# A chunked scan on Trainium2: a full-array matmul whose result is not read ahead of each state step and of the product with the states

## The chip, the cores and the metric

The kernel runs on one core of one Trainium2 chip. The metric is device time in microseconds (us) for one execution, lower is better. A core has TensorE (PE in the profile; its weight loads are listed as PEld), VectorE (DVE), ScalarE (ACT), GpSimd (POOL) and SyncE (SP), which issues the transfers.

## The reference

A recurrence over 768 time steps for 32 heads (4 batches of 8) of width 40, followed by two dense layers. The change lies in the recurrence alone.

```python
def _attn_ref(r, k, v, w, a, b) -> np.ndarray:
    ...
    for t in range(S):
        ...
        y[:, :, t] = np.einsum('bhd,bhde->bhe', rt, state)
        Sa = np.einsum('bhde,bhe->bhd', state, at)
        state_decay = state * wt[:, :, None, :] - np.einsum('bhd,bhe->bhde', Sa, bt)
        state = state_decay + np.einsum('bhd,bhe->bhde', vt, kt)
    return y.astype(np.float32)

def reference(**kwargs):
    ...
    attn_out = _attn_ref(**attn_kwargs)
    B, H, S, D = attn_out.shape
    x = np.ascontiguousarray(attn_out.transpose(0, 2, 1, 3)).reshape(B * S, H * D)
    x = _moe_ref(x=x, **moe_kwargs)
    return _moe2_ref(x=x, **moe2_kwargs)
```

`_moe_ref` multiplies two projections of 320 to 1536 elementwise and projects back; `_moe2_ref` sums four experts of width 1024 with a relu, weighted by normalized probabilities.

## The kernel before

The program has two stages that follow each other: the scan, which ends in the DRAM tensor `xd`, and the dense layers, which read it (`hps`, `ops` and lines from L1069 on).

The scan cuts the 768 steps into 12 chunks of 64 (`CN`, `CK`) and takes two heads at a time, one on partitions 0 to 39 and one on 64 to 103; there are 16 such pairs. Within a chunk the recurrence is turned into products of small matrices and the inverse of a triangular one; between chunks a state of 40x40 is carried. Each pair passes through a front half and a back half, and the program runs the front of pair n together with the back of pair n - 1. This is a turn. The loop (`over_turns`) holds two turns per iteration, and the order of PE's work in a turn is written out by hand in `pe_turn_of`.

Front of a pair: `pe_mb` (L240, L245), the first products; `pe_turn_kb` (L254), transposes by the identity; `pe_level_z` and `pe_level_s` (L297, L307), four levels of the triangular inverse in tiles of 32x32, each between a product and a small DVE operation; `pe_km` (L264), `pe_join` (L321, L323), `pe_at` (L274), `pe_p0` (L286).

Back of a pair: `pe_tap` (L337), `pe_mct` (L351), `pe_against` (L361), the eleven state steps `pe_step` (L375, L382), `pe_ut` in two groups (L397, the product with the states), `pe_sd` (L408), `pe_rr` (L426, L427) and `pe_y` (L443, L446).

A state step c forms the next state in one of two PSUM banks `sps[b]`, b = c % 2. It waits until ACT has read that bank's earlier state (`se[b]`), multiplies `kbt` by `vu` (L375), then waits until ACT has put the state of step c - 1 into `st` (`se[1 - b]`) and adds `mct` by `st` (L382). ACT (L566) scales the result into `st`. The steps stand between the groups of the front: steps 0 to 5 between the level products, step 6 after the last of them, 7 to 10 between the joins, transposes and `pe_at`. ut(0) stands between two level products, ut(1) behind rr of the first group. Both groups of `pe_ut` write columns 0 to 383 of a bank of `dpool`; a state takes columns 0 to 39 of its bank.

`ident` (the 128x128 identity) and `ones` are filled once by POOL at the start. DVE makes the decays of the next pair ahead of time, and the masked products (L705) that `pe_rr` hands to `pe_y`; POOL makes the next pair's operands `at` and `kb`.

Of the kernel before, what the change touches and what calls it, by code (L numbers as in the profile page):

```python
# [11 lines left out]
P = 128  # L12
# [8 lines left out]
CK = 64  # L21
CN = S // CK
NG = CN // 2
# [42 lines left out]
def build(nc, wflat, w2, a2, kb2, rT, vT, vtok, wa, wb, wo, w1, w2e, dp, out):  # L66
# [4 lines left out]
    with top:  # L71
# [23 lines left out]
        def sb(stack, name, shape, dt=F32):  # L95
            return stack.enter_context(nc.sbuf_tensor(name, shape, dt))
# [4 lines left out]
        ident = sb(top, "ident", [P, P])  # L101
# [4 lines left out]
        ones = sb(scan, "ones", [P, CN * (CK + 1)])  # L106
# [59 lines left out]
        dpool = [psc.enter_context(nc.psum_tensor(f"back{p}", [P, 512], F32)) for p in range(2)]  # L166
# [15 lines left out]
        mm, tr = nc.tensor.matmul, nc.tensor.transpose  # L182

        def eh(h):
            return slice(HB * h, HB * h + D)
# [13 lines left out]
        def chunks(g):  # L199
            return range(g * NG, g * NG + NG)  # L200

        def cut(bank, n, cols, at_=0):
            return bank[:, at_:at_ + n * cols].rearrange("p (c t) -> p c t", t=cols)
# [16 lines left out]
        def d_free(eng, m, use):  # L220
            b, k = use
            eng.wait_ge(s["de"][b], ND[b] * m + k)
# [5 lines left out]
        def d_done(eng, m, use):  # L228
            b, k = use
            eng.wait_ge(s["de"][b], ND[b] * m + k + 1)  # L230
# [123 lines left out]
        def pe_against(pe, m, u, name, part, g):  # L354
# [7 lines left out]
                              start=True, stop=True)  # L362
            last.then_inc(s["df"][use[0]], 1)

        def pe_step(pe, m, u, c):
            b = c % 2
            if c == 0:
                pe.wait_ge(s["vk"][u], 32 * (m - u) + 64)
                for g in range(2):
                    d_done(pe, m, D_USE["tap"][g])  # L370
            pe.wait_ge(s["se"][b], NS[b] * m + c // 2)
            pe.sem_inc(s["begun"])
            o = sps[b]
            for h in range(2):
                i = mm(o[eh(h), 0:D], kbt[u][:, c, h, :], vu[u][:, h, c, :], start=True, stop=(c == 0))  # L375
            if c:
                if c == 1:
                    d_done(pe, m, D_USE["mct"])
                pe.wait_ge(s["se"][1 - b], NS[1 - b] * m + (c - 1) // 2 + 1)
                pe.sem_inc(s["begun"])  # L380
                for h in range(2):
                    i = mm(o[eh(h), 0:D], mct[:, h, c, :], st[:, c, :], start=False, stop=True)  # L382
            i.then_inc(s["sf"][b], 1)

        def pe_ut(pe, m, g):
            use = D_USE["ut"][g]
            o = cut(dpool[use[0]], NG, CK)
            if g:
                d_done(pe, m, D_USE["tat"][1])
                pe.wait_ge(s["se"][0], NS[0] * m + 6)  # L390
            else:
                pe.wait_ge(s["se"][0], NS[0] * m + 3)
            d_free(pe, m, use)
            pe.sem_inc(s["begun"])
            for i, c in enumerate(chunks(g)):
                for h in range(2):
                    last = mm(o[eh(h), i, :], st[eh(h), c, :], tat[eh(h), c, :], start=True, stop=True)  # L397
            last.then_inc(s["df"][use[0]], 1)
# [50 lines left out]
        def pe_turn_of(pe, n, u, first, last):  # L449
# [19 lines left out]
            rear(pe_mct, w)  # L469
            front(pe_level_s, 0, 0)  # L470
            rear(pe_step, w, 0)
            front(pe_level_s, 0, 1)
            front(pe_km, u, 0)
            front(pe_level_z, 1, 0)
            rear(pe_against, w, "tat", 0, 0)
            front(pe_level_z, 1, 1)
            rear(pe_step, w, 1)
            front(pe_level_s, 1, 0)
            front(pe_km, u, 1)
            front(pe_level_s, 1, 1)  # L480
            rear(pe_step, w, 2)
            front(pe_level_z, 2, 0)
            rear(pe_against, w, "tat", 0, 1)
# [9 lines left out]
            rear(pe_step, w, 5)  # L493
            front(pe_level_s, 3, 0)
            rear(pe_ut, 0)
            front(pe_level_s, 3, 1)
            rear(pe_step, w, 6)
# [11 lines left out]
            rear(pe_rr, 0, 0)  # L509
            rear(pe_rr, 1, 0)  # L510
            rear(pe_ut, 1)
            rear(pe_sd)
            rear(pe_rr, 0, 1)
# [1110 lines left out]
```

## Time and profile before

| | |
|---|---|
| median of 3 runs | 2176.84 us (2174.41 to 2177.52) |
| the profiled execution | 2190.63 us, its span 2188.9 us |
| mean granted TensorE clock of the span | 0.803 |
| PE busy | 2012.0 us, 92% |
| DVE, ACT, POOL busy | 644.7, 523.7, 491.4 us |
| chain that ended last | PE 90%, issue 6% |

All durations below come from the profiled execution. "Granted clock" is the share of full speed that the chip's throttle let TensorE have: 1.00 is 2.4 GHz, 0.50 is 1.2 GHz. "issue" as the cause of an idle time means that the profile shows nothing that the engine waited for. Matmuls overlap in the array, so the distance between the starts of two groups says more than the duration of one. Every float32 matmul of the scan appears as two records of PE and two weight loads.

### The profile page before, as it was taken

How to read it: one execution, taken by the hardware profiler on the slowest of the kernel's cores; microseconds unless marked ns; L12 is line 12 of the kernel's file. 1: busy time of each engine (PE TensorE's matmuls, PEld its weight loads, DVE VectorE, ACT ScalarE, POOL GpSimd, SP SyncE). 2: the span in 40 equal slices, each digit the busy share in tenths (PEclk: the TensorE clock that was granted, in tenths of full speed). 3: DMA queues.
4: the chain of work that ended last, by engine and by line, in shares of the span. 5: the costliest groups of instructions: out<-in, count | busy, mean ns of one | idle time of the engine just before them, and what ended most of it. 6: DMA issues, size and time to landing. Idle time of an engine off the chain costs nothing.

```text
span 2188.9 us, 76389 instructions
## 1 busy us (share of the span) xinstructions
PE 2012.0 (92%) x33448; PEld 1821.2 (83%) x33448; DVE 644.7 (29%) x1391; ACT 523.7 (24%) x1099; POOL 491.4 (22%) x408
## 2 busy tenths in 40 slices
PE   4988898888898888899699999999999999999998
PEld 3878888778888878788588888888999999999998
DVE  5333333333333333333211111112222222222222
ACT  1212221212212212212242222232123223223221
POOL 3201121201121201121283223242113114114000
PEclk9755555555555555555799999999999999999999
DMA  3111101111101111101230000010001001001000
GB/s 92 29 47 46 47 13 37 47 47 46 42 22 34 47 47 46 47 11 39 89 98 15 15 1 29 0 46 7 1 4 50 1 0 53 0 0 39 24 21 27
DMA packets 64438, 71.50 MB, mean 33 GB/s; under 512 B 31081, under 2 KB 53610, under 8 KB 64170
## 3 DMA queue, kind: packets, MB, share of 16 engines
q1 hardware_dynamic: 64170, 67.25, 11.0%
q8 instruction: 251, 4.11, 0.8%
q14 instruction: 17, 0.14, 0.0%
HBM read 59.36 MB, written 7.87 MB: 31 GB/s over the span
## 4 chain that ended last, share of the span: by engine, by line
PE 90%; issue 6%; ACT 1%; POOL 1%; DVE 1%; DMA 1%; SPq 1%; DVEq 0%; POOLq 0%
PE hps L1069 27%; PE ops L1079 7%; PE ops L1078 7%; PE ops L1077 7%; PE level L307 5%; PE level L297 4%; PE back L361 4%; PE state L375 2%; PE back L397 2%; PE front L274 2%; PE front L264 2%; PE back L337 2%; PE back L443 2%; PE front L286 2%; PE front L240 2%
## 5 line engine op out<-in xcount | busy, mean ns | idle before, releaser
L1069 PE MATMUL hps<-xh,wA 128*128 128x512 f32 x1320 | 350.4, 395 | 18.0 <-ACT xh L1205 11.4
L1069 PEld LDWEIGHTS hps<-xh,wA 128*128 128x128 f32 x1320 | 239.6, 189 | 55.6 <-issue 11.6
L1376 DVE SCALAR_TENSOR_TENSOR hl<-hps,hh 128x512 fp32r<-128x512 f32 x192 | 132.8, 692 | 494.7 <-ACT hh L1248 494.7
L1079 PE MATMUL ops<-wB,hl 128*128 128x320 f32 x768 | 237.3, 309 | 0.0
L1078 PE MATMUL ops<-wB,hh 128*128 128x320 f32 x768 | 237.1, 309 | 0.0
L1077 PE MATMUL ops<-wB,hh 128*128 128x320 f32 x768 | 236.5, 308 | 0.0
L1248 ACT ACTIVATE hh<-hps 128x512 fp32r<-128x512 f32 x192 | 115.0, 599 | 501.6 <-PE hps L1069 501.6
L1069 PE MATMUL hps<-xl,wA 128*128 128x512 f32 x792 | 223.6, 391 | 0.0
L1069 PEld LDWEIGHTS hps<-xl,wA 128*128 128x128 f32 x792 | 149.6, 189 | 33.0
L1451 POOL TENSOR_TENSOR xl<-x,xh 128x1536 fp32r<-128x1536 f32 x23 | 80.8, 3514 | 411.7 <-ACT xh L1210 411.7
L1077 PEld LDWEIGHTS ops<-wB,hh 128*128 128x128 f32 x768 | 144.2, 188 | 6.5
L1078 PEld LDWEIGHTS ops<-wB,hh 128*128 128x128 f32 x768 | 144.2, 188 | 6.5
L307 PE MATMUL level<-zs,tt 32*32 32x16 f32 x6144 | 111.6, 206 | 39.0 <-issue 38.7
L1353 DVE TENSOR_TENSOR ab<-asb,hps 128x512 f32<-128x512 f32 x72 | 49.5, 687 | 329.4 <-ACT asb L1230 329.4
L1458 POOL TENSOR_TENSOR hl<-ab,hh 128x512 fp32r<-128x512 f32 x72 | 93.3, 1296 | 233.4 <-ACT hh L1234 233.0
L1079 PEld LDWEIGHTS ops<-wB,hl 128*128 128x128 f32 x768 | 144.2, 188 | 0.0
L297 PE MATMUL level<-tc,nt 32*32 32x16 f32 x6144 | 106.7, 203 | 37.9 <-issue 36.9
L307 PEld LDWEIGHTS level<-zs,tt 32*32 32x32 f32 x6144 | 94.8, 141 | 55.7 <-issue 48.2
L297 PEld LDWEIGHTS level<-tc,nt 32*32 32x32 f32 x6144 | 90.3, 138 | 56.6 <-issue 50.9
L566 ACT ACTIVATE st<-state,wins 104x40 f32<-104x40 f32 x176 | 51.7, 294 | 254.1 <-PE state L382 190.3
L833 POOL TENSOR_TENSOR kb<-rkb,winv 104x768 f32<-104x768 f32 x34 | 61.4, 1807 | 200.2 <-DVE winv L641 196.7
L641 DVE RECIPROCAL winv<-win 104x64 f32<-104x64 f32 x204 | 98.2, 511 | 0.0
(146 smaller groups left out, 3465.6 us busy)
## 6 DMA issues: line engine op xcount, KB each, us to landing
rkb<-in_kb SPq DMA_DIRECT2D x72, 120.0 KB
raw<-in_w SPq DMA_DIRECT2D x32, 192.0 KB, 2.3
raw<-in_w2e SPq DMA_DIRECT2D x32, 160.0 KB, 2.2
vu<-in_vtok SPq DMA_DIRECT2D x64, 60.0 KB, 2.8
wn<-in_wflat SPq DMA_DIRECT2D x16, 240.0 KB, 5.2
rz<-in_rT SPq DMA_DIRECT2D x32, 120.0 KB
vt<-in_vT SPq DMA_DIRECT2D x32, 120.0 KB
xd<-yt SPq DMA_DIRECT2D x32, 120.0 KB
```

The source lines that it names most:

```text
L297: last = mm(half[g][blk(b), i * 16:i * 16 + 16], nt[blk(b), c, 0:BK], upper(tc[blk(b), c, :], SMALL[l]), start=True, stop=True)
L307: last = mm(half[g][blk(b), i * 16:i * 16 + 16], tt[blk(b), c, :], zs[blk(b), c, :], start=True, stop=True)
L361: last = mm(o[eh(h), i, :], xr2[u][bh(h), c, part * D:part * D + D], tf[u][bh(h), c, :], start=True, stop=True)
L641: nc.vector.reciprocal(winv[:, c, :], win[:, c, 1:CK + 1]).then_inc(s["win"], 1)
L1069: i = nc.tensor.matmul(hps[:, bank, :], w[:, k, :], (xl if low else xh)[par][:, x, :], start=(q == 0), stop=(q == len(PASSES) - 1))
L1077: nc.tensor.matmul(o, hh[:, f % 4, cols], w[:, 0, :], start=(f == 0), stop=False)
L1078: nc.tensor.matmul(o, hh[:, f % 4, cols], w[:, 1, :], start=False, stop=False)
L1079: i = nc.tensor.matmul(o, hl[:, f % 4, cols], w[:, 0, :], start=False, stop=(f == groups - 1))
L1248: nc.scalar.activation(hh[:, f % 4, :], hps[:, f % 4, :], ACT.Relu).then_inc(d["hh"], 1)
L1376: nc.vector.scalar_tensor_tensor(out=hl[:, f % 4, :], in0=hps[:, f % 4, :], scalar=0.0, in1=hh[:, f % 4, :].bitcast(F32), op0=ALU.max, op1 ...
L1451: nc.gpsimd.tensor_tensor(xl[par][:, :, :], x2[:, :, bass.ds(n * TT, TT)], xh[par][:, :, :].bitcast(F32), ALU.subtract).then_inc(d["xl"], 1)
L1458: nc.gpsimd.tensor_tensor(hl[:, f % 4, :], ab[:, f % 2, :], hh[:, f % 4, :].bitcast(F32), ALU.subtract).then_inc(d["hl"], 1)
```

## The change

A helper `pe_unread` multiplies the identity by 128 columns of ones: 128 rows, 128 columns of weights, 128 columns streamed. The result goes to columns 384 to 511 of a bank and no engine reads it. `pe_step` calls it ahead of its first matmul, on the state's own bank, behind the wait for that bank; `pe_ut` calls it ahead of its first matmul, on the bank that it is about to write. No wait, semaphore or transfer is changed.

```diff
+        def pe_unread(bank):
+
+            mm(bank[:, NG * CK:NG * CK + P], ident[:, :], ones[:, 0:P], start=True, stop=True)
+
         def pe_step(pe, m, u, c):
...
             pe.wait_ge(s["se"][b], NS[b] * m + c // 2)
             pe.sem_inc(s["begun"])
             o = sps[b]
+            pe_unread(o)
             for h in range(2):
                 i = mm(o[eh(h), 0:D], kbt[u][:, c, h, :], vu[u][:, h, c, :], start=True, stop=(c == 0))
...
                 pe.wait_ge(s["se"][0], NS[0] * m + 3)
             d_free(pe, m, use)
             pe.sem_inc(s["begun"])
+            pe_unread(dpool[use[0]])
             for i, c in enumerate(chunks(g)):
                 for h in range(2):
                     last = mm(o[eh(h), i, :], st[eh(h), c, :], tat[eh(h), c, :], start=True, stop=True)
```

Below, each row is one or more matmuls of the program with the columns of weights by the columns streamed (the rows of the array are not printed); from the helper on, the line numbers of the changed kernel are 4 to 6 higher. PE in the loop, from ut(0) through step 6 to step 7, before:

```order
L397 MATMUL back<-tat,st 40x64 x12
L307 MATMUL level<-zs,tt 32x16 x24
L375 MATMUL state<-vu,kbt 40x40 x2
L379 REGISTER_ALU
L382 MATMUL state<-st,mct 40x40 x2
L315 REGISTER_ALU
L321 MATMUL level<-tc,nt 32x32 x24
L375 MATMUL state<-vu,kbt 40x40 x2
```

The same place with the change:

```order
L367 MATMUL back<-ones,ident 128x128
L403 MATMUL back<-tat,st 40x64 x12
L307 MATMUL level<-zs,tt 32x16 x24
L367 MATMUL state<-ones,ident 128x128
L380 MATMUL state<-vu,kbt 40x40 x2
L384 REGISTER_ALU
L387 MATMUL state<-st,mct 40x40 x2
L315 REGISTER_ALU
L321 MATMUL level<-tc,nt 32x32 x24
L367 MATMUL state<-ones,ident 128x128
L380 MATMUL state<-vu,kbt 40x40 x2
```

Nothing moved: one row L367 stands ahead of ut and of each step. PE with the change around steps 8 and 9, ahead of `pe_at`:

```order
L254 MATMUL front<-ident,kb 128x104 x4
L367 MATMUL state<-ones,ident 128x128
L380 MATMUL state<-vu,kbt 40x40 x2
L384 REGISTER_ALU
L387 MATMUL state<-st,mct 40x40 x2
L314 REGISTER_ALU
L315 REGISTER_ALU
L323 MATMUL level<-z,tt 32x32 x24
L367 MATMUL state<-ones,ident 128x128
L380 MATMUL state<-vu,kbt 40x40 x2
```

Here two unread matmuls stand 24 small ones apart, with the transposes of L254 ahead of the first.

## Rows read from the trace of the kernel before

**Rows 1.** The page, busy time of PE, and granted clock in 40 slices.

```profile
PE 2012.0 (92%) x33448; PEld 1821.2 (83%) x33448; DVE 644.7 (29%) x1391; ACT 523.7 (24%) x1099; POOL 491.4 (22%) x408
...
PEclk9755555555555555555799999999999999999999
```

**Rows 2.** Busy time by stretch: bounds, length, PE, PEld, DVE, ACT, POOL, clock, DMA.

```profile
533.00:536.00 3.00, 2.19 (x144) 1.95 (x144) 1.56 (x4) 0.00 (x0) 0.00 (x0) 1.00 0.68 160
...
533.00:564.00 31.00, 26.43 (x980) 23.46 (x980) 14.23 (x38) 3.73 (x10) 3.48 (x2) 0.55 0.08 20
569.54:587.90 18.36, 17.66 (x364) 17.22 (x360) 3.34 (x6) 2.54 (x7) 1.48 (x1) 0.52 0.01 2
519.60:649.30 129.70, 116.69 (x3440) 106.76 (x3440) 49.17 (x123) 27.21 (x74) 22.17 (x16) 0.57 0.15 40
59.00:1070.00 1011.00, 890.74 (x26390) 815.01 (x26389) 371.28 (x929) 212.55 (x579) 164.55 (x120) 0.58 0.14 38
```

**Rows 3.** Timeline of PE in y: start us, us, engine, line, operation, shapes, records.

```profile
583.52 0.65 PE L443 MATMUL back<-rm,kbt 128*40 128x64 f32 x8
...
584.17 0.43 PE L443 MATMUL back<-rm,kbt 128*40 128x64 f32 x4
...
586.73 0.43 PE L443 MATMUL back<-rm,kbt 128*40 128x64 f32 x4
...
587.46 0.28 PE L443 MATMUL back<-rm,kbt 128*40 128x64 f32 x4
...
587.68 0.28 PE L443 MATMUL back<-rm,kbt 128*40 128x64 f32 x4
```

**Rows 4.** Timeline of PE at the start of two turns; the bracket is idle time before.

```profile
522.58 1.49 PE L240 MATMUL front<-kb,at 40*64 40x32 f32 x24 [3.06 <-issue]
...
527.29 3.47 PE L337 MATMUL back<-xr,tf 64*64 64x80 f32 x48 [0.22 <-issue]
530.69 1.65 PE L254 MATMUL front<-ident,kb 104*128 104x104 f32 x8
532.27 1.25 PE L297 MATMUL level<-tc,nt 32*32 32x16 f32 x96
...
591.10 1.88 PE L337 MATMUL back<-xr,tf 64*64 64x80 f32 x48 [0.26 <-issue]
592.91 0.93 PE L254 MATMUL front<-ident,kb 104*128 104x104 f32 x8
593.77 1.16 PE L297 MATMUL level<-tc,nt 32*32 32x16 f32 x96
```

**Rows 5.** Timeline of PE in the level part, and two stretches of it.

```profile
555.67 0.29 PE L307 MATMUL level<-zs,tt 32*32 32x16 f32 x5 [0.94 <-issue]
...
559.75 0.30 PE L297 MATMUL level<-tc,nt 32*32 32x16 f32 x9 [0.48 <-issue]
...
563.78 0.40 PE L307 MATMUL level<-zs,tt 32*32 32x16 f32 x12 [0.46 <-issue]
...
555.67:559.75 4.08, 3.60 (x126) 3.19 (x125) 1.78 (x5) 0.79 (x2) 1.54 (x1) 0.50 0.02 4
559.75:563.78 4.03, 3.57 (x125) 3.15 (x124) 1.91 (x5) 0.29 (x1) 0.26 (x1) 0.50 0.01 4
```

**Rows 6.** The page, DMA queue of kind instruction: transfers, MB, share.

```profile
q8 instruction: 251, 4.11, 0.8%
```

**Rows 7.** Timeline of steps 6 and 9, `pe_at`, DVE's L705 and ut(1).

```profile
564.11 0.36 PE L375 MATMUL state<-vu,kbt 128*40 128x40 f32 x4
...
569.12 0.36 PE L375 MATMUL state<-vu,kbt 128*40 128x40 f32 x4
...
569.54 2.79 PE L274 MATMUL front<-ident,at 40*64 40x40 f32 x48
...
577.75 0.56 DVE L705 TENSOR_TENSOR rm<-back,masku 128x384 f32<-128x384 f32 x1 [0.37 <-PE back L427]
...
578.41 1.50 PE L397 MATMUL back<-tat,st 40*40 40x64 f32 x24 [0.70 <-issue]
```

## The prediction

> **What bounds the kernel now.** I read the page first, then stretches, then single rows. The page [rows 1] has TensorE (PE) busy for 92% of the span, and its clock line splits the run in two: slices 2 to 20 of 40, the scan, stand at tenths of 5 to 7, and the dense layers behind them at 9. Only the scan is touched. The reader should see that the chain is PE's own work and that half of it runs at the lower of two levels, 1.2 GHz instead of 2.4.
>
> The stretches [rows 2] say where. The scan lasts from about 59 to 1070 us with a mean granted clock of 0.58. Two turns of the loop take 129.7 us and 3440 matmul records. One turn has two halves that differ. In its level part (533 to 564 us) PE is busy 26.43 of 31 us. In its tail (569.54 to 587.90 us: the products at, p0, rr, ut, sd, y) PE is busy 17.66 of 18.36 us at 0.52. So the tail is plain PE time at half clock.
>
> What PE did before its clock rose can be read in the product y [rows 3]. Its L443 groups, 128 rows deep, are 2.56 us / 6 = 0.427 us apart from 584.17 to 586.73 us, and 0.22 us apart at 587.46 us: the clock rose about 3.6 us into these deep matmuls, which begin at 583.52 us. The 64x64 products of L337 and the transposes of L254, from 527 to 532 us [rows 4], stand ahead of another rise: 533 to 536 us reads 1.00 [rows 2]. The level part as a whole, 85% busy mostly with 32x32 tiles, reads 0.55, and the tail with its 40-row tiles stays low until y. At either level the same work [rows 4] costs: L337 3.40 us and 1.81 us, L254 1.58 us and 0.86 us. The ratio is 0.53 to 0.54.
>
> A second limit shows inside the level part [rows 5]. PE stops in the middle of a group of equal matmuls, where nothing of another engine can be missing, at 555.67, 559.75 and 563.78 us, for 0.94, 0.48 and 0.46 us. Between two such stops lie 126 and 125 matmul records, with as many weight loads, and 4.08 and 4.03 us. The queue of kind instruction [rows 6] has 251 transfers; the 33448 matmuls and 33448 loads of the page divide into 267 per transfer. I read this as program code arriving in pieces of some 125 matmuls, one per 4.05 us at best: a floor that the clock does not move. The Trainium skill ("Runtime: NRT & Kernel Launch", Instruction fetch mechanics) has code come in blocks of 256 instructions, which agrees, and calls crossing into the next block mostly hidden, which these stops contradict; without a floor the tail below would be 1.3 us shorter, the sum 21 us lower.
>
> **The change part by part.** Nothing is removed and no wait is added. Thirteen unread matmuls enter each back half: one per step 0 to 10, one per ut(0) and ut(1). Over 16 pairs that is 208. They read ident and ones, written once at the start, and write columns 384 to 511 of a bank whose wait already stands ahead of them; the results use columns below 384. No DMA, no other engine.
>
> *Price of one.* A matmul of float32 appears as two records here. The nearest row is L254, whose weights also fill 128 columns: 1.58 us / 8 = 0.20 us a record at half, 0.11 us at full clock [rows 4]. From below, L443's pace (0.427 us for 8 records of 64 columns, 0.053 us each) scaled to 128 columns gives 0.107 us. So one unread matmul costs 0.21 to 0.40 us at half clock; I take 0.40 us, because its weight load is as wide as L254's, and 0.22 us at full clock.
>
> *In the level part.* Steps 0 to 5 and ut(0) bring seven. Each lies between two code stops of 0.46 to 0.94 us [rows 5], so its 0.40 us fills a stop. If that cover were gone it would cost 7 x 0.40 = 2.8 us a turn. What is not covered is code: 26 records more per turn, 26 / 125.5 x 4.05 = 0.84 us.
>
> *Steps 6 to 9.* At 564.11 us step 6 starts its matmuls and at 569.12 us step 9 [rows 7], with full-width transposes between, and PE has no stop. Four unread matmuls fall here within 5 us. I take it that the clock rises in or just behind this stretch, some 18 us earlier than now: matmuls of many rows and columns stand close together here, as ahead of the rises seen. The unread ones that still run at half add about 0.5 us that nothing hides.
>
> *The tail.* At full clock its 18.36 us less one wait of 0.70 us (for DVE's mask product L705, which ends at 578.31 us, before L397 [rows 7]) become 17.66 x 0.53 + 0.70 = 10.1 us, and two unread matmuls make it 10.6. But 364 + 4 records take 368 / 125.5 x 4.05 = 11.9 us to arrive. The floor wins: 11.9 us, a gain of 6.5 us. I take 6.0, since the rise will sometimes come in the tail. What is late next is code, not an engine: POOL works 1.48 us of these 18.36 [rows 2], so the operands of the next turn lie ready, and the stop of 3.06 us at the head of every second turn [rows 4] stays.
>
> *Sum.* 6.0 - 0.84 - 0.5 = 4.7 us a turn, 75 us over 16. The profiled execution took 2190.63 us, which gives 2115.6; it stands 13.8 us above the median of 2176.84, and the sum against the median is **2102 us**. About 0.2%, 4.4 us, is what a measurement of this kernel tells from no change.
>
> **The rivals.**
> *The clock does not rise (slower).* In the tail PE is busy 96% of the time and the clock reads 0.52 [rows 2]: being busy does not raise it, so thirteen more matmuls need not. The six from step 6 on then run at half where nothing hides them: 6 x 0.40 = 2.4 us, and seven others' code 0.45 us: 2.85 us a turn, +46 us, 2223 us. Bounds are code alone (0.84 us a turn, 2190) and nothing hidden (13 x 0.40, 2260). It decides if the tail still reads about 0.52. The Trainium skill ("TensorE: Matmul & The Clock Gate", Part 1: The HAM clock gate) says that the monitor sets the clock by how busy PE has recently been; by that alone the scan would run at full clock already and the change could only add, and this trace disagrees at 0.52. Against the rival: the two rises shown follow matmuls of many rows and columns, and these are the largest form there is.
> *The rise is short.* The clock comes up around steps 7 to 9 and falls again in at or rr, whose tiles use 40 rows. About 3 us are gained and 1.3 paid: 27 us, 2150 us. For it: the rise at 533 us is given back within the level part, 0.55 in the mean [rows 2].
> *Full clock everywhere.* Then code binds throughout: (1720 + 26) / 125.5 x 4.05 = 56.3 us, plus half of the 3.06 us stop, 57.9 us a turn against 64.85: 112 us, 2065 us. Against it: one unread matmul per 4 us of 32x32 tiles in the level part.
> *Code does not bind the tail*: 21 us less, 2081 us.
> *A wash*: half the tail at full clock and all thirteen paid in full, 2177 us.
>
> **How the numbers follow.** Forecast 0.60; short rise 0.13; everywhere 0.07; no code floor 0.03; a wash 0.05; no rise 0.12. The first four are faster by over 0.2%: 0.83. Within 0.2%: 0.05. Slower: 0.12. The range runs from 2060 (just under full clock everywhere) to 2180 (the wash with its spread); it leaves out the slower case and little else.
>
> **What would show it.** 416 records of the unread matmul; a tail of about 12 us at a granted clock near 1.0; the level part still near half clock with its stops 4 us apart; two turns in about 120 us; everything from the dense layers on as before. It is wrong if the tail stays at 0.52, if the clock is up and the tail still takes 18 us, or if the level part grows by more than 1 us.

## The result, and the profile after

The changed kernel takes 2268.09 us (median of 4 runs, 2267.47 to 2269.4); the kernel before, on the same chip, 2177.18 us (2174.41 to 2177.86). The ratio is **1.0421, interval 1.0403 to 1.0439**: about 91 us slower, where 75 us faster was forecast. The slower rival came true in kind, but its 2223 us, and even its upper bound of 2260, were too low.

The profiled execution took 2269.4 us. Its page, first the span, then the busy time, the granted clock in 40 slices and the code queue:

```profile
span 2267.7 us, 77221 instructions
...
PE 2136.0 (94%) x33864; PEld 1914.7 (84%) x33864; DVE 647.0 (29%) x1391; ACT 525.5 (23%) x1099; POOL 490.7 (22%) x408
...
PEclk9655555555555555555679999999999999999999
...
q8 instruction: 258, 4.23, 0.8%
```

Against [rows 1] there are 416 more PE records (13 matmuls x 16 pairs x 2), and PE is busy 124.0 us longer. The span grew by only 78.8 us (2188.9 to 2267.7), so PE's idle time fell, from 2188.9 - 2012.0 = 176.9 to 2267.7 - 2136.0 = 131.7 us. The page alone gives the balance: **124 us of unread matmuls paid, 45 us of idle time filled, and nothing gained from the clock**, whose scan slices are no higher than before. The profiled execution of the kernel before stands 13.8 us above its median and that of the changed kernel 1.3 us, so the pages differ by 79 us where the medians differ by 91, and of the 45 us some 12 may be that difference: read the filled idle time as 33 to 45 us. The other engines work as long as before (DVE 647.0 us against 644.7, ACT 525.5 against 523.7, POOL 490.7 against 491.4).

The stretches of the changed kernel: two tails, two turns, the scan, and steps 6 to 9 (bounds, length, busy us of PE, PEld, DVE, ACT, POOL, granted clock, DMA share, GB/s):

```profile
603.03:622.80 19.77, 19.06 (x369) 18.09 (x368) 3.35 (x6) 2.26 (x5) 0.00 (x0) 0.53 0.01 2
529.54:550.11 20.57, 19.86 (x368) 18.75 (x364) 3.34 (x6) 2.27 (x5) 0.00 (x0) 0.50 0.01 3
552.66:694.38 141.72, 130.17 (x3492) 116.53 (x3493) 48.85 (x122) 27.25 (x74) 22.13 (x16) 0.58 0.14 37
59.00:1148.00 1089.00, 1010.78 (x26714) 904.41 (x26714) 371.76 (x928) 213.41 (x578) 164.20 (x119) 0.58 0.13 35
...
521.40:529.50 8.10, 8.10 (x152) 6.77 (x144) 2.78 (x8) 3.88 (x12) 5.75 (x5) 0.50 0.01 2
```

The answer to the forecast stands in the clock column. The tail reads 0.50 and 0.53, as it read 0.52 before [rows 2]; over the 15 turns of the scan that can be matched it takes 19.5 to 20.6 us, against 18.0 to 19.3 before (18.8 in the mean). Steps 6 to 9, where the prediction put the rise, are the last row: PE is busy for 8.10 of 8.10 us and the clock stays at 0.50. The whole scan went from 1011 to 1089 us at the same mean clock of 0.58.

What one unread matmul costs is read from the distance between starts. PE's timeline of the changed kernel, steps 6 to 9 at half clock, and one early step that ran at full clock (start us, us, engine, line, operation, shapes, records):

```profile
521.47 0.80 PE L367 MATMUL state<-ones,ident 128*128 128x128 f32 x2
522.19 0.36 PE L380 MATMUL state<-vu,kbt 128*40 128x40 f32 x4
...
525.19 0.96 PE L254 MATMUL front<-ident,kb 104*128 104x104 f32 x4
525.94 0.68 PE L367 MATMUL state<-ones,ident 128*128 128x128 f32 x2
526.54 0.36 PE L380 MATMUL state<-vu,kbt 128*40 128x40 f32 x4
...
528.39 0.80 PE L367 MATMUL state<-ones,ident 128*128 128x128 f32 x2
529.12 0.36 PE L380 MATMUL state<-vu,kbt 128*40 128x40 f32 x4
...
529.54 2.79 PE L274 MATMUL front<-ident,at 40*64 40x40 f32 x48
...
566.55 0.46 PE L367 MATMUL state<-ones,ident 128*128 128x128 f32 x2
566.94 0.27 PE L380 MATMUL state<-vu,kbt 128*40 128x40 f32 x4
```

From L367 to the next L380 it is 0.72, 0.60 (behind the transposes of L254) and 0.73 us at half clock, and 0.39 us at full clock. The prediction took 0.40 and 0.22. `pe_at` (L274) takes 2.79 us, exactly as in [rows 7]. Steps 6 to 9 up to L274 take 8.07 us (521.47 to 529.54) against 5.43 (564.11 to 569.54 in [rows 7]): 2.6 us more for four of them, with nothing hidden.

Where the filled idle time was is shown by the waits, by line of PE (waited for, us in total, times, longest). Before:

```profile
PE level L307 <- issue: 38.7, 43, 2.6
PE level L297 <- issue: 36.9, 40, 3.5
...
PE front L240 <- issue: 17.9, 7, 3.1
...
PE back L351 <- issue: 2.5, 10, 0.3
```

After:

```profile
PE front L240 <- issue: 23.3, 12, 3.5
...
PE level L307 <- issue: 14.4, 17, 1.8
PE back L351 <- issue: 14.3, 22, 2.5
...
PE level L297 <- issue: 10.4, 12, 1.8
```

The stops of the level products fell from 75.6 to 24.8 us; a part of them moved to the first products (L240) and `pe_mct` (L351), 17.2 us more together. So the level part covered unread matmuls, as forecast: 2.8 us a turn by the pages (45.2 / 16), of the 7 x 0.72 = 5.0 us that seven of them take at half clock.

### The profile page after: what moved, and what is told of

It reads as the page before. It is cut to its first block, busy times and chain, and to the rows that moved or that the text cites. A ratio compares the mean times of both kernels' runs of the same rounds, so it can differ in the third digit from the quotient of the medians.

```text
span 2267.7 us, 77221 instructions
## 1 busy us (share of the span) xinstructions
PE 2136.0 (94%) x33864; PEld 1914.7 (84%) x33864; DVE 647.0 (29%) x1391; ACT 525.5 (23%) x1099; POOL 490.7 (22%) x408
## 4 chain that ended last, share of the span: by engine, by line
PE 93%; issue 4%; POOL 1%; DMA 1%; DVE 1%; ACT 1%; SPq 1%; DVEq 0%; POOLq 0%; ACTq 0%
PE hps L1075 26%; PE ops L1085 7%; PE ops L1084 7%; PE ops L1083 7%; PE state L367 5%; PE level L307 4%; PE level L297 4%; PE back L361 4%; PE state L380 2%; PE front L264 2%; PE back L403 2%; PE back L337 2%; PE front L274 2%; PE front L286 2%; PE back L449 2%
## 5 line engine op out<-in xcount | busy, mean ns | idle before, releaser
L367 PE MATMUL state<-ones,ident 128*128 128x128 f32 x352 | 131.6, 475 | 0.4
L297 PE MATMUL level<-tc,nt 32*32 32x16 f32 x6144 | 101.7, 203 | 10.5 <-issue 10.4
```

The lines of the kernel that those rows point to most:

```text
L297: last = mm(half[g][blk(b), i * 16:i * 16 + 16], nt[blk(b), c, 0:BK], upper(tc[blk(b), c, :], SMALL[l]), start=True, stop=True)
L367: mm(bank[:, NG * CK:NG * CK + P], ident[:, :], ones[:, 0:P], start=True, stop=True)
```

## The experiments

The theory after the result: the four matmuls of steps 6 to 9, each alone among small ones, don't raise the clock, and each costs nearly twice the price taken. Three readings of the first half stood against each other: the operands (identity and ones) are the reason; the matmuls stand too thin; or no such matmul raises the clock. For the price: its weight loads, or its stream. Twelve kernels followed; their edits are shown against the changed kernel, with ... for what is left out. Where a ratio is given, the interval stands in brackets, each against the kernel before on the same chip. "Rises" counts, in the profiled execution, the tails of 15 turns whose mean clock is above 0.6. It is a count from one execution of each kernel.

**1. Real data in place of the identity.** The same thirteen places, but 128 columns of `kbt` as both operands.

```diff
-        def pe_unread(bank):
...
+        def pe_unread(bank, u, c):
+            some = kbt[u][:, c:c + 2, :, :].rearrange("p c h e -> p (c h e)")[:, 0:P]
+            mm(bank[:, NG * CK:NG * CK + P], some, some, start=True, stop=True)
...
-            pe_unread(o)
+            pe_unread(o, u, min(c, CN - 2))
```

> The same thirteen unread matmuls a turn, but both operands are 128 columns of kbt (random data) instead of the identity and ones. Theory 'operands': a product of zeros and ones hardly counts for the clock; with random data it rises around steps 6 to 9, the tail (at to y) falls from about 19 us towards 12, and the time lies between 2130 and 2210 us. Theory 'too thin': two unread matmuls of 0.72 us within 3 us, whatever they hold, do not raise it; the clock stays at 0.52 to 0.58 in the scan and the time stays within 10 us of the changed kernel's 2268. Theory 'array load': the identity as stationary operand makes no difference to the price, so the unread pair costs 0.72 us at half clock here too.

2277.7 us, ratio 1.0400 (1.0371 to 1.0429): the change's own ratio. No tail rises. One tail among the stretches of this kernel:

```profile
609.32:629.89 20.57, 19.86 (x370) 18.82 (x368) 3.35 (x6) 2.27 (x5) 0.00 (x0) 0.50 0.01 2
```

The price is the same too, 0.72 us (L367 starts at 579.73 us, L380 at 580.45). The operands make no difference here.

**2 and 3. Eight in a row ahead of step 9, none elsewhere**, with the identity and ones (2) and with `kbt` (3).

```diff
-            pe_unread(o)
+            if c == 9:
+                for _ in range(8):
+                    pe_unread(o)
...
-            pe_unread(dpool[use[0]])
```

> Eight unread matmuls (identity, ones) in a row ahead of step 9 and none elsewhere. Theory 'too thin': a row of eight is 3.4 us (0.43 us each, the second of two hiding its weight load) to 5.8 us (0.72 each) of full-array work, and the clock rises at its end: the tail takes 11 to 13 us instead of 18, and the turn changes by -3 to +1 us, the time lies between 2130 and 2195 us. Theory 'operands': the clock stays low, the row costs 3.4 to 5.8 us a turn, and the time lies between 2230 and 2270 us.

> The same row of eight ahead of step 9 with 128 columns of kbt as both operands. Both theories: the clock rises at its end, the tail takes 11 to 13 us, the time lies between 2130 and 2195 us. If it stays low here too, matmuls like these do not raise it at all, and the time lies between 2230 and 2270 us.

2198.87 us, ratio 1.0045 (1.0017 to 1.0073), and 2196.54 us, 1.0043 (1.002 to 1.0067). Both lie just above the range expected (to 2195 us). The same form that does nothing when spread out now raises the clock: in 12 and in 14 of 15 turns, 2.4 to 5.0 us behind the first matmul of the row by the trace's clock records. PE's timeline of the third kernel at the row, and behind it:

```profile
565.34 3.78 PE L367 MATMUL state<-kbt 128*128 128x128 f32 x16
569.05 0.36 PE L382 MATMUL state<-vu,kbt 128*40 128x40 f32 x4
...
569.44 1.59 PE L274 MATMUL front<-ident,at 40*64 40x40 f32 x48
```

and the tail that begins there, as a stretch:

```profile
569.44:583.54 14.10, 13.39 (x366) 12.99 (x364) 3.33 (x6) 2.15 (x5) 0.00 (x0) 0.76 0.01 3
```

`pe_at` takes 1.59 us in place of 2.79 (0.57 of it), and the tail 14.1 us in place of 18.8: 4.7 us gained. But its clock reads 0.76, not 1.0: it falls again at 576.15 us, in the products of 40 rows behind ut(1). The row itself takes 3.7 us (565.34 to 569.05), 0.46 us for each, and PE's idle time is 9 us longer (2191.5 - 2005.6 against 176.9). So gain and price nearly cancel. The theory that no such matmul raises the clock falls. "Too thin" holds: that it is the spacing and not the number is shown by experiments 7 and 9, six matmuls spread out, four of them at steps 6 to 9 (0 of 15), against five in a row (11 of 15); a row of four was not tried.

**4. Sixteen columns streamed**, the weights still 128 columns wide.

```diff
-            mm(bank[:, NG * CK:NG * CK + P], ident[:, :], ones[:, 0:P], start=True, stop=True)
+            mm(bank[:, NG * CK:NG * CK + 16], ident[:, :], ones[:, 0:16], start=True, stop=True)
```

> The thirteen unread matmuls with 16 streamed columns instead of 128; the weight loads stay 128 wide. Theory 'array load' (most of the price is loading 128 columns of float32 twice with nothing beside it): the pair still costs 0.35 to 0.5 us at half clock and the time lies between 2205 and 2240 us. Theory 'streaming' (the price is the streaming of 128 columns): the pair costs under 0.2 us and the time lies between 2180 and 2200 us.

2247.0 us, ratio 1.0265 (1.0231 to 1.0298), a little above what was expected. PE's timeline:

```profile
570.68 0.61 PE L367 MATMUL state<-ones,ident 128*128 128x16 f32 x2
571.22 0.36 PE L380 MATMUL state<-vu,kbt 128*40 128x40 f32 x4
```

An eighth of the stream still leaves 0.54 of 0.72 us. So most of the price isn't the stream. What is left that is as wide as before is the weight load; the changed kernel's groups of loads by shape (line, engine, operation, shapes, count, then busy us and mean ns of one):

```profile
L367 PEld LDWEIGHTS state<-ones,ident 128*128 128x128 f32 x352 | 84.7, 298 | 8.4 <-issue 0.8
...
L254 PEld LDWEIGHTS front<-ident,kb 104*128 104x128 f32 x192 | 25.5, 187 | 3.8 <-issue 1.5 <-ACT nt L529 0.4
```

298 ns for one load of L367 against 187 ns for one of L254, the row the price was taken from. Both means mix the two levels of the clock; over the loads at 0.50 alone the trace of the changed kernel gives 313 and 218 ns, over those at 1.00 188 and 155 ns. Two loads of 313 ns are 0.63 us, but such durations overlap and are no sum: with sixteen columns a load at 0.50 takes 313 ns as well, and the whole 0.54 us. A fixed cost of every record is not told apart from the loads here. The Trainium skill ("TensorE: Matmul & The Clock Gate", LDWEIGHTS (loading the stationary operand)) gives a load a time that grows with its columns of weights; an estimate by its formula is 107 ns for 128 columns. These float32 loads, 128 columns wide in both rows, are well above it and differ from each other.

**5. A row of five ahead of step 8 to raise the clock, and single ones behind it to hold it.**

```diff
-            pe_unread(o)
+            for _ in range({8: 5, 10: 1}.get(c, 0)):
+                pe_unread(o)
...
-            pe_unread(dpool[use[0]])
+            if g:
+                pe_unread(dpool[use[0]])
...
+            pe_unread(bank)
```

The last added line stands in `pe_rr`, ahead of each of its four groups.

> Five unread matmuls in a row ahead of step 8, right behind the transposes, and one each ahead of step 10, ut(1) and the four rr groups. Theory 'density': the row raises the clock at its end and the singles, 0.2 us each at full clock, hold it through rr, ut and sd, where the eight in a row lost it again. The row costs 2.3 us (0.46 each), the singles 1.2 us, the tail falls by 6 to 7 us: the turn is 2 to 4 us shorter than before, the time 2120 to 2155 us beside a before of about 2186. Theory 'the small tiles lose it whatever stands among them': the clock falls in rr as with the eight in a row, and the time stays between 2180 and 2205 us.

2250.16 us, ratio 1.0285 (1.0226 to 1.0344): a miss, some 62 us slower. In the profiled execution 7 of 15 tails rise, two of them to the end. One that held, and one without a rise:

```profile
174.10:188.52 14.42, 13.71 (x378) 12.40 (x376) 3.35 (x6) 2.85 (x7) 0.00 (x0) 1.00 0.01 3
443.67:468.00 24.33, 23.62 (x377) 21.36 (x376) 3.35 (x6) 2.63 (x7) 0.00 (x0) 0.52 0.01 2
```

The singles cost more than they hold. The eight tails without a rise take 24.3 to 24.6 us where those before took 18.8, so six singles cost some 5.7 us there, 0.95 each, more than the 0.72 of one between the steps; why was not tried. The profiled execution, 2264.77 us, is the longest of the four and has the lowest mean clock (0.810, the others 0.813 to 0.829), so the others had more of the higher clock.

**6 and 7. The change in two halves**: only steps 0 to 5 and ut(0) (6), only steps 6 to 10 and ut(1) (7).

```diff
-            pe_unread(o)
+            if c < 6:
+                pe_unread(o)
...
-            pe_unread(dpool[use[0]])
+            if g == 0:
+                pe_unread(dpool[use[0]])
```

In the seventh kernel the conditions are `c >= 6` and `g == 1`.

> Seven of the thirteen: steps 0 to 5 and ut(0). Gross 7 x 0.72 = 5.0 us a turn. Theory 'the code stops hide them': about 4 us of the stops are filled, 0.5 to 1.8 us a turn is left, +8 to +30 us. Theory 'nothing hides': +65 to +80 us.

> The other six: steps 6 to 10 and ut(1). No stop lies beside them, so both theories give 6 x 0.72 = 4.3 us a turn, +60 to +75 us, if the clock stays low as it did with all thirteen. With the level part's run it should add up to the 91 us of the change.

2208.78 us, ratio 1.0123 (1.0086 to 1.016), some 27 us; and 2254.22 us, 1.0328 (1.029 to 1.0365), some 72 us. Together 99 us, near the 91 of the change. No tail rises in either; with the six of the seventh all 15 read 0.50 to 0.54. The page of the sixth:

```profile
span 2209.5 us, 76837 instructions
...
PE 2077.3 (94%) x33672; PEld 1869.4 (85%) x33672; DVE 644.4 (29%) x1391; ACT 524.0 (24%) x1099; POOL 490.8 (22%) x408
```

and of the seventh:

```profile
span 2254.3 us, 76773 instructions
...
PE 2076.3 (92%) x33640; PEld 1869.1 (83%) x33640; DVE 644.7 (29%) x1391; ACT 525.1 (23%) x1099; POOL 490.7 (22%) x408
```

Both make PE some 65 us busier. In the sixth the idle time falls to 132.2 us, 44.7 less than before; in the seventh it stays at 178.0. So all the cover is in the level part, and all that stands from step 6 on is paid in full.

**8. Code alone in the level part**: twelve matmuls of 32x32 weights and one column, in place of each full one ahead of steps 0 to 5; none elsewhere.

```diff
-            mm(bank[:, NG * CK:NG * CK + P], ident[:, :], ones[:, 0:P], start=True, stop=True)
+            for i in range(12):
+                r = slice(BK * (i % 4), BK * (i % 4) + BK)
+                mm(bank[r, NG * CK + i:NG * CK + i + 1], ident[r, r], ones[r, 0:1], start=True, stop=True)
...
-            pe_unread(o)
+            if c < 6:
+                pe_unread(o)
...
-            pe_unread(dpool[use[0]])
```

> Instead of one unread matmul, twelve of 32x32 by one column ahead of each of steps 0 to 5 and none elsewhere: next to no array work (24 records at the level products' pace of 0.017 us are 0.4 us), but 48 instructions more a step. Theory 'code floor': a piece of 125 matmuls takes 4.05 us to arrive, so 24 records cost 0.77 us, six steps 4.6 us a turn, +60 to +75 us, and the stops stay. Theory 'the stops are something else': the 0.4 us fill the stops of 0.46 to 0.94 us, and the time moves by 0 to +15 us.

2238.34 us, ratio 1.0279 (1.02 to 1.0358): some 61 us, with a wide spread (2222 to 2255 us). The page is of an execution of 2227.12 us, one of the two shorter of four:

```profile
span 2225.4 us, 80997 instructions
...
PE 2045.3 (92%) x35752; PEld 1857.0 (83%) x35752; DVE 647.4 (29%) x1391; ACT 524.0 (24%) x1099; POOL 490.7 (22%) x408
...
q8 instruction: 274, 4.49, 0.8%
```

These 2304 records make PE only 33 us busier, less than the 65 of experiment 6, and yet none of the idle time is filled (180.1 us against 176.9) and the kernel is slower than the sixth. Instructions cost in the level part whatever they do; work without many instructions fills the stops. That is what the prediction's reading of the stops says. Its 144 records a turn at the pace of [rows 5] would be 144 / 125.5 x 4.05 x 16 = 74 us, inside the interval (44 to 78 us) near its upper end.

**9. A row of five ahead of step 8, nothing else.** From here on only counts and places differ.

```diff
-            pe_unread(o)
+            if c == 8:
+                for _ in range(5):
+                    pe_unread(o)
...
-            pe_unread(dpool[use[0]])
```

> Only the row of five ahead of step 8. With the singles this row raised the clock in about half of the turns. Theory 'density decides': again some turns rise and some do not; where it rises the tail takes about 14 us, else 19; the row costs 2.3 us a turn. The time lies between -10 and +25 us of before. If the singles had been what raised the clock, no turn rises and the row costs 30 to 40 us.

2175.56 us, ratio 0.9968 (0.9941 to 0.9994): some 7 us faster, the interval only just clear of no change. 11 of 15 tails rise: five to 0.76 as in experiment 2, four to 0.67 to 0.69, two to the end. The profiled execution, 2163.67 us, is the shortest of nine. One that held, and one that never rose:

```profile
347.44:358.57 11.13, 10.42 (x364) 10.00 (x360) 3.31 (x6) 2.91 (x8) 0.33 (x1) 1.00 0.02 4
...
413.98:432.21 18.23, 17.52 (x365) 17.01 (x364) 3.34 (x6) 2.53 (x7) 0.00 (x0) 0.53 0.01 3
```

The full-clock tail holds no unread matmul: 11.13 us, of which 10.42 are PE's work and 0.71 us the wait ahead of ut(1).

**10, 11 and 12. A row to raise the clock and three in a row at ut(1) to hold it**: eight and six ahead of step 9, seven ahead of step 8.

```diff
-            pe_unread(o)
+            for _ in range(7 if c == 8 else 0):
+                pe_unread(o)
...
-            pe_unread(dpool[use[0]])
+            for _ in range(3 if g else 0):
+                pe_unread(dpool[use[0]])
```

> The row of eight ahead of step 9, which raised the clock in nearly every turn, and a row of three at ut(1), where it was lost again. Theory 'density decides and holds': the clock stays up to the end of y; the tail takes 11.9 us plus 0.75 for the three (the code floor, not half of 18.4), the row 3.8: 16.4 us against 18.8, a gain of 2 to 2.5 us a turn, 30 to 40 us faster than before. Theory 'rr loses it anyway': the tail stays at about 14 us plus 0.75 to 1.4, the time lies between 0 and +25 us of before.

> The same with a row of six. It costs 2.8 us instead of 3.8. Theory 'density decides': if six still raise the clock in every turn, this gains 1 us a turn over the row of eight, 45 to 55 us faster than before; if it rises in some turns only, it is slower than the row of eight.

> The row of seven ahead of step 8, right behind the transposes (there five raised the clock in 11 of 15 turns), and the row of three at ut(1), which held it to the end of y wherever it had risen. Theory 'density decides and holds': the clock rises in nearly every turn and the tail takes about 12 us in nearly all; the row costs 3.2 us a turn, the tail gains 6.5, the turn is about 2.5 to 3 us shorter: 35 to 50 us faster than before, the first version clear of it. If the rise fails in a third of the turns or more, the time lies within 15 us of before.

| | us | ratio | rises, of 15 | held to the end |
|---|---|---|---|---|
| 10, eight ahead of step 9 | 2187.61 | 0.9997 (0.9969 to 1.0024) | 10 | 8 |
| 11, six ahead of step 9 | 2201.24 | 1.0076 (1.0051 to 1.0102) | 9 | 9 |
| 12, seven ahead of step 8 | 2157.12 | **0.9861 (0.983 to 0.9891)** | 14 | 10 |

Two stretches of the tenth, a held tail and one without a rise:

```profile
584.68:596.67 11.99, 11.28 (x372) 10.80 (x370) 3.31 (x6) 2.15 (x5) 0.00 (x0) 1.00 0.02 4
644.19:663.82 19.63, 18.92 (x369) 18.11 (x366) 3.35 (x6) 2.15 (x5) 0.00 (x0) 0.53 0.01 3
```

and of the twelfth, a held tail and one in which the clock fell as the three at ut(1) began (at 561.66 us, the three start at 561.49):

```profile
620.22:632.20 11.98, 11.27 (x370) 10.73 (x366) 3.31 (x6) 2.80 (x7) 0.00 (x0) 1.00 0.02 4
556.14:572.63 16.49, 15.78 (x372) 15.15 (x370) 3.33 (x6) 2.90 (x8) 0.00 (x0) 0.69 0.01 3
```

Where the row works and the three hold, the tail is 12.0 us with the three in it. Where the row fails, all its matmuls and the three are paid at half clock. The tenth kernel missed what was expected of a clock that holds (30 to 40 us faster), because the rise did not come in 5 of 15 turns; the eleventh, slower than the tenth, came out as was expected for a row that fails in some turns. The twelfth is faster than both and some 30 us faster than the kernel before: ten tails save 18.8 - 12.0 = 6.8 us, four save 2.3, together 77 us; sixteen rows of 3.2 us cost 51; that leaves 26. Less than expected (35 to 50), since the rise doesn't come or hold in every turn, and since the stops take a part back. Its page, of an execution of 2171.66 us, and PE's wait at the head of a turn:

```profile
span 2169.9 us, 77029 instructions
...
PE 1978.1 (91%) x33768; PEld 1789.7 (82%) x33768; DVE 644.1 (30%) x1391; ACT 523.7 (24%) x1099; POOL 490.9 (23%) x408
...
PE front L240 <- issue: 27.0, 13, 4.3
```

PE is 33.9 us less busy than before [rows 1], but its idle time is 14.9 us longer (2169.9 - 1978.1 = 191.8 against 176.9), of which 9.1 us stand ahead of the first products (27.0 against 17.9).

## Why the prediction was wrong, and where it was right

**The step that failed is the one on steps 6 to 9: "I take it that the clock rises in or just behind this stretch".** It gave as its reason that matmuls of many rows and columns "stand close together here". The four unread matmuls there stand 1.9 to 2.6 us apart, start to start, and the clock stayed at 0.50 through 8.10 us without a pause of PE. Put together into rows of five to eight ahead of step 8 or 9, matmuls of the same form raised it in 9 to 14 of 15 turns (experiments 2, 3, 9 to 12), and in 7 with singles behind the row (experiment 5); six spread from step 6 on raised it in none (experiment 7). So matmuls of this form can raise the clock, but four of them at this spacing don't. The two rises that the prediction drew on [rows 3, 4] follow unbroken groups, 3.6 us of y (L443 and L446 by turns) and 5 us of L337 and L254; what stands at steps 6 to 9 is single matmuls between many small ones, and that difference was in the order already. The rival's argument, that being busy does not raise the clock, was the better reading.

On the rule of the Trainium skill that spoke against the change ("TensorE: Matmul & The Clock Gate", Part 1: The HAM clock gate), by which the clock follows how busy PE has recently been: the changed kernel disagrees still more plainly, with 8.10 of 8.10 us busy, as the profile counts it, at 0.50.

**The term that was mis-sized is the price of one.** 0.40 us came from L254, whose loads are as wide. But L254 comes in groups of equal matmuls and the unread one comes alone: 0.72 us alone and 0.46 in a row of eight, where the two records of L254 take 0.38 (0.75 us for four, at 525.19 us above). Experiment 4 shows that 0.18 us of the 0.72 goes with 112 of its 128 columns of stream, twice. The loads are the likely rest, which no run shows: none changed the width of the loads alone. Why a load of L367 takes longer than one of L254 wasn't tried either. The lower bound, 0.21 us, scaled from the pace of L443, was not approached even in a row.

With that price the slower rival comes out. From step 6 on: 2.6 us for steps 6 to 9 and 1.5 us for the two in the tail (20.57 against 19.1 us where both read 0.50) are 4.1 us a turn; the prediction had 2.4. The level part: experiment 6 leaves 27 / 16 = 1.7 us a turn; the prediction had 0.45. Together 5.8 x 16 = 93 us, and 91 was measured. The rival's upper bound, 13 x 0.40 = 5.2 us a turn, fell short because its price was.

**In the level part** the reasoning held and the size did not. The stops do cover unread matmuls: 44.7 us of 65 by the pages of experiment 6, 38 by the medians (65 - 27). But seven at 0.72 us are 5.0 us a turn, and the stops of the level products were 4.7 (75.6 / 16), some five a turn (83 / 16), not one for each. That 0.72 us sticks out of a stop of 0.46 or 0.48 [rows 5] is argued, not shown. That the stops come from code agrees with experiment 8, and with the trace of the kernel before: its queue of kind instruction moves 16384 bytes at 552.81, 557.39 and 561.45 us, one transfer behind each of the stops that end at 551.10, 555.67 and 559.75 us. The test set, that the level part must not grow by more than 1 us, failed by 0.7.

**The tail at full clock.** The forecast of 11.9 us came out by luck. The held tail of experiment 9 takes 11.13 us, and with two unread matmuls at 0.39 us it would be 11.9; but the only stop in it is the wait of 0.71 us, and its 364 records come at 10.42 x 125.5 / 364 = 3.6 us per 125.5, so 4.05 us is no floor there. What kept it from 10.1 us is the ratio of the two clocks, 0.57 for these tiles (1.59 / 2.79 for `pe_at`) and not 0.53, and that the 17.66 us taken for half clock had a part of the higher clock in it (0.52): a tail at 0.50 throughout takes 19.1. The gain of some 7 us a turn that a held clock brings was there to be had, and experiment 12 has a part of it.

**As forecast**: 416 records, no new wait on another engine, the dense layers untouched, the deciding sign (a tail at about 0.52 means slower).

**Still open**: why the same row raises the clock in one turn and not in the next. Eight ahead of step 9 did so in 12 and 14 turns without the three at ut(1) and in 10 with them, though the three come behind the row. But each count is of one execution, and the executions of a kernel differ: that of experiment 10 has the lowest mean clock of its twelve (0.829, the others up to 0.849), that of experiment 9 the highest of its nine (0.828; the lowest has 0.818). So these counts don't order the kernels by count or place of the row. It may hang on when in the turn the row falls; no run settles that.

## What to carry to other kernels

A lone matmul is priced by a lone one, not by the pace of a group: look for a row where an equal load stands between other tiles. Here it cost almost twice the group's pace, 0.72 against 0.38 us. Work added to raise the clock must be shown to raise it by a stretch of the trace that has its spacing, not only its shapes; if it fails, all of it is paid at the lower clock. Where an engine stops for code, one instruction with much work can be cheaper than many with little (experiments 6 and 8: 27 and 61 us for 65 and 33 us of added PE time); the idle time on the page, span less PE busy, tells the two apart.

## What was not expected of the hardware

Random data and the identity gave the same clock and the same price (experiments 1 and 3 against the change and experiment 2: ratios 1.0400 and 1.0421, 1.0043 and 1.0045). A clock once raised was lost some 7 us behind the row, in the products of 40 rows, though PE had only the one pause of 0.71 us there: 0.76 in the mean of nearly all the risen tails of experiments 2 and 3. And the kernels whose turns rise or don't differ from one execution to the next, and the clock goes with it: experiment 10 took 2169 to 2206 us in twelve executions at mean clocks of 0.829 to 0.849, the kernel before on that chip 2175 to 2197 us in 22 at 0.802 to 0.807.
